# Attention and two MLPs in one kernel: the inverse root of the mean square of the first tokens, taken in columns of 128 rows

## The diff under test

The mean square of 384 tokens is now a tile of 128 rows and 3 columns, one token for each element, made by three matmuls with one column of `onesm` as the moving operand. VectorE adds the epsilon while it reads it; ScalarE takes `Ln` and then `Exp` with scale -0.5; VectorE makes one Newton step on the 128x3 tile and writes three 128x128 diagonal matrices into `SQ[:, 1]`; one TensorE matmul of 384 columns with `onesm` spreads them over all partitions, and VectorE copies that into a buffer of its own, `RI`, which GpSimd reads. ScalarE's table set for logarithm and exponential is loaded at the start. The squares of `c` 1 wait for the spreading matmul of `c` 0 (`bc_done`), where they waited for GpSimd's multiplications.

```diff
@@ -37,8 +37,8 @@
 T_LAG, V_LAG, O_LAG = 2, 3, 4
 ALL = B * STEPS
 
-SQ_STEPS, MS_STEP, ROOT_STEP = ((5, 6, 7, 10), (1, 2, 5, 6)), (14, 8), (15, 10)
-RINV = 4
+SQ_STEPS, MS_STEP, BC_STEP = ((5, 6, 7, 10), (1, 2, 5, 6)), (14, 8), (18, 12)
+GROUPS_OF_ROWS = CH // P
 
 def q_block(u):
 
@@ -144,6 +144,8 @@
         ST = sb("ST", [P, 2, 7, 2 * P], F32)
         WU0 = sb("WU0", [P, 2, 7, 2 * P], F32R)
         SQ = sb("SQ", [P, 2, CH], F32)
+        RI = sb("RI", [P, CH], F32)
+        RT = sb("RT", [P, 4, CH // P], F32)
         onesm = sb("onesm", [P, P], F32)
         gcol = sb("gcol", [P, KT], F32)
         eps = sb("eps", [P, 1], F32)
@@ -182,7 +184,8 @@
         SW = sb("SW", [P, 2, SCW], F32)
         BK = pb("BK", [P, 8, BANK], F32)
         WU = (WU0, WU1)
-        MS = BK[:, 7, P:P + CH]
+        MS = BK[:, 7, P:P + CH // P]
+        RB = BK[:, 7, P:P + CH]
         MW = [BK[:, j, 0:CH] for j in (1, 5)]
         ROWS = HF[:, 8:12].rearrange("p a f -> p (a f)").rearrange("p (r f) -> p r f", f=DM)
 
@@ -226,7 +229,8 @@
         wu0_hi = sem("wu0_hi"); wu0_lo = sem("wu0_lo"); xc0_hi = sem("xc0_hi"); xc0_lo = sem("xc0_lo")
         onesm_set = sem("onesm_set")
         sq_done = sem("sq_done"); sq_sum = sem("sq_sum"); ms_done = sem("ms_done"); ms_read = sem("ms_read")
-        rms_done = sem("rms_done"); rinv_done = sem("rinv_done"); xn_done = sem("xn_done"); xg_done = sem("xg_done")
+        ln_done = sem("ln_done"); guessed = sem("guessed"); newton = sem("newton"); diag_done = sem("diag_done")
+        bc_done = sem("bc_done"); rinv_done = sem("rinv_done"); xn_done = sem("xn_done"); xg_done = sem("xg_done")
         sqw_done = sem("sqw_done"); sqw_sum = sem("sqw_sum"); msw_done = sem("msw_done")
         rmsw_done = sem("rmsw_done"); rinvw_done = sem("rinvw_done"); xnw_done = sem("xnw_done")
         s_done = sem("s_done"); wu_hi = sem("wu_hi"); wu_lo = sem("wu_lo")
@@ -414,11 +418,11 @@
 
             def norm(c):
 
-                pool.wait_ge(rinv_done, RINV * (c + 1))
+                pool.wait_ge(rinv_done, c + 1)
                 for t in range(KT):
                     pool.wait_ge(xg_done, KT * c + t + 1)
                     x = X[:, t, c * CH:(c + 1) * CH]
-                    pool.tensor_tensor(x, x, SQ[:, 0], ALU.mult).then_inc(xn_done, 1)
+                    pool.tensor_tensor(x, x, RI[:], ALU.mult).then_inc(xn_done, 1)
 
             def first_split(j):
 
@@ -560,15 +564,18 @@
                     act.nop(nofuse=True)
                 act.activation(SQ[:, min(t, 1)], X[:, t, bass.ds(c * CH, CH)], ACT.Square).then_inc(sq_done, 1)
 
-            def root(c):
+            def guess_root(c):
+
                 act.wait_ge(ms_read, c + 1)
-                act.activation(SQ[:, 0], SQ[:, 0], ACT.Sqrt, bias=eps[:, 0:1]).then_inc(rms_done, 1)
+                act.activation(RT[:, 1], RT[:, 0], ACT.Ln).then_inc(ln_done, 1)
+                act.wait_ge(ln_done, c + 1)
+                act.activation(RT[:, 2], RT[:, 1], ACT.Exp, scale=-0.5).then_inc(guessed, 1)
 
             def batch(b, first=False, last=False):
                 for n in range(STEPS):
                     c = b - 1
-                    if c in (0, 1) and n == ROOT_STEP[c]:
-                        root(c)
+                    if c in (0, 1) and n == MS_STEP[c] + 1:
+                        guess_root(c)
                     for hh in range(2):
                         if n >= T_LAG or not first:
                             evacuate(b, n - T_LAG, hh)
@@ -581,9 +588,10 @@
                             act.wait_ge(onesm_set, 2)
                             act.wait_ge(o_evac, b * STEPS - (0 if c == 0 else 3))
                             if c:
-                                act.wait_ge(xn_done, KT)
+                                act.wait_ge(bc_done, 1)
                         square(c, SQ_STEPS[c].index(n))
 
+            act.preload_act_table_set("natural_log_exp_and_others")
             act.wait_ge(qk_in[0], 2 * 16)
             for hh in range(2):
                 act.activation(KA[:, 0, hh], Kraw[:, 0, hh], ACT.Copy).then_inc(k_first, 1)
@@ -807,10 +815,21 @@
                 dve.wait_ge(sq_done, c * KT + t + 1)
                 dve.tensor_tensor(SQ[:, 0], SQ[:, 0], SQ[:, 1], ALU.add).then_inc(sq_sum, 1)
 
-            def rinv(c, i):
-                cols = slice(i * CH // RINV, (i + 1) * CH // RINV)
-                dve.wait_ge(rms_done, c + 1)
-                dve.reciprocal(SQ[:, 0, cols], SQ[:, 0, cols]).then_inc(rinv_done, 1)
+            def refine_root(c):
+
+                ms, work, y = RT[:, 0], RT[:, 3], RT[:, 2]
+                dve.wait_ge(guessed, c + 1)
+                dve.tensor_tensor(work, y, y, ALU.mult).then_inc(newton, 1)
+                dve.wait_ge(newton, 4 * c + 1)
+                dve.tensor_tensor(work, work, ms, ALU.mult).then_inc(newton, 1)
+                dve.wait_ge(newton, 4 * c + 2)
+                dve.tensor_scalar(work, work, -0.5 * DM, 1.5 * DM, ALU.mult, ALU.add).then_inc(newton, 1)
+                dve.wait_ge(newton, 4 * c + 3)
+                dve.tensor_tensor(work, work, y, ALU.mult).then_inc(newton, 1)
+                dve.wait_ge(newton, 4 * c + 4)
+                for g in range(GROUPS_OF_ROWS):
+                    dve.tensor_scalar(SQ[:, 1, g * P:(g + 1) * P], ident[:], work[:, g:g + 1], None, ALU.mult
+                                      ).then_inc(diag_done, 1)
 
             def batch(b, first=False, last=False):
                 for n in range(STEPS):
@@ -827,13 +846,18 @@
                         c = b - 1
                         if c in (0, 1) and n == MS_STEP[c] and hh == 0:
                             dve.wait_ge(ms_done, c + 1)
-                            dve.tensor_copy(SQ[:, 0], MS).then_inc(ms_read, 1)
+                            dve.tensor_scalar(RT[:, 0], MS, RMS_EPS, None, ALU.add).then_inc(ms_read, 1)
+                        if c in (0, 1) and n == BC_STEP[c] and hh == 0:
+                            dve.wait_ge(bc_done, c + 1)
+                            if c:
+                                dve.wait_ge(xn_done, KT)
+                            dve.tensor_copy(RI[:], RB).then_inc(rinv_done, 1)
                     if c in (0, 1):
                         for t in range(1, KT):
                             if n == SQ_STEPS[c][t] + 1:
                                 add_square(c, t)
-                        if ROOT_STEP[c] < n <= ROOT_STEP[c] + RINV:
-                            rinv(c, n - ROOT_STEP[c] - 1)
+                        if n == MS_STEP[c] + 2:
+                            refine_root(c)
 
             for hh in range(2):
                 dve.wait_ge(q_hi, hh + 1)
@@ -1044,7 +1068,13 @@
 
             def mean_square(c):
                 pe.wait_ge(sq_sum, (c + 1) * (KT - 1))
-                pe.matmul(MS, onesm[:], SQ[:, 0], start=True, stop=True).then_inc(ms_done, 1)
+                for g in range(GROUPS_OF_ROWS):
+                    last = pe.matmul(MS[:, g:g + 1], SQ[:, 0, g * P:(g + 1) * P], onesm[:, 0:1], start=True, stop=True)
+                last.then_inc(ms_done, 1)
+
+            def broadcast(c):
+                pe.wait_ge(diag_done, GROUPS_OF_ROWS * (c + 1))
+                pe.matmul(RB, onesm[:], SQ[:, 1], start=True, stop=True).then_inc(bc_done, 1)
 
             def batch(b, first=False, last=False):
                 for n in range(STEPS):
@@ -1053,11 +1083,16 @@
                     if c in (0, 1) and n == MS_STEP[c]:
                         pe.wait_ge(o_evac, b * STEPS + n - V_LAG - 1)
                         mean_square(c)
+                    if c in (0, 1) and n == BC_STEP[c]:
+                        pe.wait_ge(o_evac, b * STEPS + n - V_LAG - 1)
+                        broadcast(c)
                     if n >= T_LAG or not first:
                         transposes(b, n - T_LAG, 0)
                     scores(b, n, 1)
                     if c in (0, 1) and n == MS_STEP[c]:
                         pe.wait_ge(ms_read, c + 1)
+                    if c in (0, 1) and n == BC_STEP[c]:
+                        pe.wait_ge(rinv_done, c + 1)
                     if n >= T_LAG or not first:
                         transposes(b, n - T_LAG, 1)
                     if n >= V_LAG or not first:
```

## The computation

```python
# attention: q, k, v [4, 8, 576, 64], s [4, 8, 576]
scores = q @ k.T / 8, causal; plus min(-(cum_i - cum_j), 0), cum = cumsum(max(s, 0))
x = softmax(scores) @ v, heads side by side            # [2304, 512]
# first MLP, d_ff 1536
rms = np.sqrt(np.mean(x * x, axis=-1, keepdims=True) + 1e-06)
xn = x / rms * rms_g
y = (silu(xn @ w_gate) * (xn @ w_val)) @ w_out
# second MLP, d_ff 2048
h = y @ w_in
out = (h - np.tanh(h)) @ w_out2
```

## Baseline

| | value |
|---|---|
| median of 3 runs | 1053.72 us (1052.88 to 1057.49) |
| the profiled execution: its time / its span | 1055.79 us / 1054.0 us |
| PE busy | 1008.6 us, 96% |
| PEld busy (weight loads, beside PE) | 918.6 us, 87% |
| DVE busy | 758.3 us, 72% |
| ACT busy | 547.9 us, 52% |
| POOL busy | 607.1 us, 58% |

### Its profile

How to read it: one execution, slowest core, us unless ns; L and a number is a source line. 1 busy time by engine, 2 the same in 40 slices (tenths; PEclk the granted TensorE clock), 3 DMA queues, 4 the chain that set the end, 5 groups by cost and what they waited for, 6 DMA issues and landing times.

```text
span 1054.0 us, 18065 instructions
## 1 busy us (share of the span) xinstructions
PE 1008.6 (96%) x6084; PEld 918.6 (87%) x6084; DVE 758.3 (72%) x1517; ACT 547.9 (52%) x1161; POOL 607.1 (58%) x580
## 2 busy tenths in 40 slices
PE   5999888999999999999999999999999999999998
PEld 4776656777999999999999999999889998899887
DVE  6778767776889767888767665689665886568643
ACT  5667657675554455543544444555454554455432
POOL 6975667892877326776238882189313982069300
PEclk9999889999999999999999999999999999999999
DMA  8344423320222212212112222122223222141112
GB/s 259 111 125 133 121 84 120 119 79 22 70 72 65 76 51 71 80 61 81 61 60 81 61 81 66 55 81 71 70 61 120 80 71 62 48 140 61 50 60 90
DMA packets 48099, 87.75 MB, mean 83 GB/s; under 512 B 5166, under 2 KB 14382, under 8 KB 48010
## 3 DMA queue, kind: packets, MB, share of 16 engines
q1 hardware_dynamic: 48010, 86.60, 26.5%
HBM read 77.28 MB, written 4.87 MB: 78 GB/s over the span
## 4 chain that ended last, share of the span: by engine, by line
PE 79%; DVE 5%; issue 2%; ACT 1%; POOL 0%; DVEq 0%; ACTq 0%
PE BK L1071 24%; PE BK L1072 24%; PE BK L1073 24%; PE OP L1040 2%; PE TP L1024 2%; PE SC L1009 1%; DVE HS L916 1%; DVE PR L769 1%; DVE X L802 1%; PE SC L1010 1%; DVE WD L909 0%; DVE PT L791 0%; ACT WD L665 0%; PE BK L1127 0%; ACT PR L533 0%
## 5 line engine op out<-in xcount | busy, mean ns | idle before, releaser
L1071 PE MATMUL BK<-XC,WU 128*128 128x384 f32 x840 | 283.8, 338 | 1.3 <-DVE T L879 0.7
L1073 PE MATMUL BK<-XC,WU 128*128 128x384 f32 x840 | 282.4, 336 | 0.0
L1072 PE MATMUL BK<-XC,WU 128*128 128x384 f32 x840 | 282.3, 336 | 0.0
L861 DVE TENSOR_TENSOR WU<-ST,WU 128x512 fp32r<-128x512 f32 x177 | 181.2, 1028 | 0.0
L391 POOL TENSOR_TENSOR ST<-ST 128x256 f32<-128x256 f32 x60 | 62.4, 1039 | 176.9 <-DMA ST<-in_w_up 176.5
L1071 PEld LDWEIGHTS BK<-XC,WU 128*128 128x128 f32 x840 | 157.5, 188 | 3.9 <-issue 2.2
L1072 PEld LDWEIGHTS BK<-XC,WU 128*128 128x128 f32 x840 | 157.6, 188 | 0.3
L1073 PEld LDWEIGHTS BK<-XC,WU 128*128 128x128 f32 x840 | 157.5, 188 | 0.0
L909 DVE TENSOR_TENSOR WD<-WR,WD 128x512 fp32r<-128x512 f32 x84 | 68.2, 812 | 114.3 <-ACT WD L665 114.2
L665 ACT ACTIVATE WD<-WR 128x512 fp32r<-128x512 f32 x84 | 53.0, 631 | 171.3 <-PE BK L1073 171.3
L609 ACT ACTIVATE WU<-ST 128x512 fp32r<-128x512 f32 x177 | 116.5, 694 | 0.4 <-POOL ST L393 0.4
(11 more groups left out here) (110 smaller groups left out, 2047.1 us busy)
## 6 DMA issues: line engine op xcount, KB each, us to landing
ST<-in_w_up SPq DMA_DIRECT2D x120, 256.0 KB, 2.8
WR<-in_w_down SPq DMA_DIRECT2D x84, 256.0 KB, 2.6
Kraw<-in_kT SPq DMA_DIRECT2D x16, 576.0 KB, 4.3
Qraw<-in_qT SPq DMA_DIRECT2D x16, 576.0 KB, 6.2
out_rows<-HF SPq DMA_DIRECT2D x18, 256.0 KB, 2.2
QO<-QA SPq DMA_DIRECT2D x15, 288.0 KB, 6.8
Vt<-in_v SPq DMA_DIRECT2D x16, 256.0 KB, 3.0
Vt<-in_v SPq DMA_DIRECT2D x16, 32.0 KB, 2.0
```

The source lines that it names most:

```text
L861: dve.tensor_tensor(WU[u % 2][:, 1, cols], ST[:, u % 2, cols], WU[u % 2][:, 0, cols].bitcast(F32), ALU.subtract).then_inc(wu_lo, 1)
L1071: pe.matmul(dst, w(0), x(0), start=start, stop=False, skip_group_check=skip_group_check)
L1072: pe.matmul(dst, w(0), x(1), start=False, stop=False, skip_group_check=skip_group_check)
L1073: return pe.matmul(dst, w(1), x(0), start=False, stop=stop, skip_group_check=skip_group_check)
```

## Expected

The prediction took TensorE to bound the kernel where the change acts. About 13.7 us removed against 3.8 us added left 9.9 us net, less 1.9 us for clock lost again: 1045.8 us, between 1041 and 1051.5 us.

## Measured

About level: a run takes 0.34% less time than it did.

| | before | after |
|---|---|---|
| median of 8 runs each | 1055.03 us (1052.88 to 1057.49) | 1051.53 us (1049.01 to 1053.26) |
| ratio of after to before | | 0.9966, 95% interval 0.9950 to 0.9982 |
| span of the profiled execution | 1054.0 us | 1049.3 us |

The change makes the kernel 3.5 us faster, a third of a per cent. The forecast was 1045.8 us, within 1041 to 1051.5 us; the measured time lies 0.03 us above the range. The forecast set out from the 1053.72 us of three runs and meant a gain of 8 us; the eight runs of the kernel before have their median 1.3 us higher, and the gain is less than half of the forecast one.

What follows compares the result with a forecast made beforehand.

Steps and rivals of the forecast that it cites:

- What the change should take away: In attention: table loads in both halves and ScalarE's wait for GpSimd go, 4.7 + 4 + 5.0, about 13.7 us.
- four table loads: Root and exponentials in attention: loads of 1.28 us go, with TensorE's gaps and lower clock, 4.7 and about 4 us.
- the squares' wait for GpSimd's multiplications: Before the second half's first square: ScalarE's 5.7 us wait goes, giving TensorE 2.4 us idle and 2.6 us clock.
- What the spreading adds: Each half: spreading matmul 0.84 us, copy wait 1.2 us, narrow matmuls 0.3 us more, reading wait 0.5 us less; 3.8 us total.
- The small VectorE steps replace longer reciprocals there and cost TensorE nothing: VectorE's small steps in each half of attention, in place of longer reciprocals: no cost to TensorE.
- The stated way to the other side: In attention: automatic table loads stay, broadcast waits lower the clock, 3.8 us added in full, 1057 us; slower by over 0.5%: 0.03.

## Afterwards

### Why the prediction was wrong

The main cause of the missing gain is the new work on VectorE: four instructions of a Newton step on 128x3 elements and three diagonals of 128x128 behind it, in each half. They are called the chain here. In the second half some of these instructions waited for GpSimd's to end, so that the chain took 5.3 us, and TensorE waited behind it. With the second half's chain moved to a place where GpSimd had nothing to do, and all work kept, the chain took 1.5 us and the kernel took 1045.54 us, 6.0 us less than the 1051.53 us of the change.

**What the change should take away: right, in mechanism and in size.** The forecast counted four table loads, with TensorE's idle gaps and lower clock behind them, at 8.7 us. With the root replaced by an exponential and nothing else changed, the kernel before took 1045.28 us, 9.6 us less than the 1054.84 us of its own runs beside it. The Trainium skill, "ScalarE: Activation LUTs", section "What ACT_TABLE_LOAD costs", gives about 1283 ns for a load, and the trace agrees with 1283 ns; its further 1.38 us of draining is not seen here, since the load began 0.01 us after the instruction before it had ended, and the root 1.30 us after the load began. The forecast counted the squares' wait for GpSimd's multiplications at 5.0 us; with a buffer of its own for the reciprocal alone the kernel took 1050.27 us, 4.6 us less. Both together gave 13.2 us, against 13.7 us forecast.

**What the spreading adds: right by its pieces, too dear in sum.** The matmul that spreads the roots over the partitions and what comes with it were put at 1.9 us for each half, 3.8 us in all. In the first half the matmul took 0.91 us for the forecast 0.84, the wait for the copy 1.23 us for 1.2, and the narrow matmuls 0.75 us, less than the wide one instead of 0.3 us more. With the logarithm's guess spread by ScalarE's diagonals, and no Newton step, the kernel took 1042.61 us, 1.4 us more than the 1041.23 us with the root replaced, the buffer of its own and nothing spread; the runs of the former lie from 1039.85 to 1045.62 us, so no more is shown than that the spreading is cheap.

**"The small VectorE steps replace longer reciprocals there and cost TensorE nothing": this step failed.** The term was put at nothing; it came to 8.9 us, which is what was gained when the chain was taken from VectorE altogether (1042.61 us). The Newton instructions take 0.16 to 0.18 us each, the three diagonals 0.68 us together, when nothing is in their way. In the second half they stood beside GpSimd's preparation of the next pair of heads, and there the chain held VectorE for 5.3 us, TensorE idled 5.64 us, and its granted clock was 0.51 and 0.81 in the 20 us from 160 to 180 us. Moved to a place where GpSimd was busy again, the chain took 5.4 us, with other instructions in it the long ones, TensorE idled 4.44 us, and the kernel took 1051.5 us. So 6.0 of the 8.9 us hang on the place; the other 2.9 us are within the scatter of the two kernels' runs.

What was swapped was not long work for short work but one kind of instruction for another. The eight reciprocals of before took 741 to 745 ns each, although four of them ran while GpSimd was at work; they never waited. The multiplications of two tiles in SBUF and the `tensor_scalar` that came in their place wait for GpSimd's instruction to end. The trace of before had shown it in a row that the forecast passed over: an addition of squares in SBUF (`L808`) took 582 ns at the median and 2203 ns once, when it began 0.03 us after a subtraction of GpSimd; it ended 0.42 us after the subtraction did, and TensorE idled 1.61 us for it. The rows are of the kernel before, a reciprocal and the addition on VectorE, each with what GpSimd did, and then TensorE:

```profile
114.82 0.74 DVE L813 RECIPROCAL SQ<-SQ 128x96 f32<-128x96 f32 x1
114.19 2.27 POOL L413 TENSOR_SCALAR X<-X,gcol 128x384 f32<-128x384 f32 x4 [0.23 <-issue]
...
154.12 2.20 DVE L808 TENSOR_TENSOR SQ<-SQ 128x384 f32<-128x384 f32 x1
154.09 1.81 POOL L429 TENSOR_TENSOR XC<-X,XC 128x768 fp32r<-128x768 f32 x1
156.47 0.88 PE L1047 MATMUL BK<-SQ,onesm 128*128 128x384 f32 x2 [1.61 <-DVE SQ L808]
```

The Trainium skill, "SBUF — State Buffer", section "Who interferes with whom", says that an instruction of VectorE with two SBUF inputs, or in a mode that uses both its ports, shares a port with GpSimd, and that the later one is blocked until the other's instruction ends. By that rule the chain would have waited, and the trace agrees to within 0.03 us: ends at 157.95 and 159.45 against GpSimd's 157.94 and 159.42.

**Why a wait of 4 us cost more than 4 us.** In the first half the chain met GpSimd too, took 2.6 us and was followed by no gap on TensorE above 0.6 us until the spreading matmul. In the second half it was twice as long. There the minima stood behind the chain, ScalarE's exponentials waited 4.94 us for the minima, and TensorE for both, 5.64 us, with the lower clock on top. That VectorE had some time to spare, enough for the first chain and not for the second, is a reading of these rows that no run tested. Over 95 to 190 us the granted clock was 0.91 before, 0.89 after, and 0.98 with the chain at its quiet place. Of the difference between the last two 1.7 us arise from 105 to 110 us, ahead of the chain and with the same instructions (0.66 against 1.00), so one execution of each says only roughly what the chain costs in clock.

**The range.** The central forecast, 1045.8 us, is close to the 1045.54 us of the kernel with the chain at a quiet place, but that is in part luck: the chain still cost some 2.9 us there, for which the forecast had nothing, while the spreading came 2.4 us cheaper than its 3.8 us, and the starting value was 1.3 us low. The range of 1041 to 1051.5 us had no room for a new wait that costs more than it replaces. The stated way to the other side was that the table loads stay and new gaps open behind the spreading; the loads went, and the new gap opened behind VectorE instead.

**What stays open.** In the two profiled executions the kernel after was 2.66 us ahead at the end of attention, 0.6 us of that from before 35 us, where nothing in the change acts, but 4.7 us ahead at the end. The other two microseconds arise in the MLPs, where nothing was changed and the work is the same; the executions of one kernel lie up to 4.6 us apart, and no run was made to find the cause.

### What to carry to other kernels

Before small instructions are put on VectorE, look at what GpSimd does in the same microseconds and at where their operands lie: an instruction of three elements a partition can last as long as GpSimd's instruction beside it, and several in a chain can wait one after another. Price a chain by its worst neighbour and not by its number of elements, and where it stands ahead of work that the critical engine needs, put it where GpSimd is idle or give it to ScalarE. And count a gap on TensorE by its length and by the lower clock that may follow it: here four table loads, 5.1 us of ScalarE, were worth 9.6 us.

### What the runs showed of the hardware

- A VectorE instruction of 128x3 elements took 0.16 us alone and up to 1.35 us beside GpSimd; a 128x128 `tensor_scalar` took 273 ns at the least and 1497 ns at the most. Where the two were compared, the small ones that waited ended within 0.03 us of GpSimd's instruction. One that began 0.02 us ahead of GpSimd's was not held.
- Not every VectorE instruction waits: reciprocals from SBUF to SBUF kept to 741 to 745 ns and copies of 128x384 from PSUM to 0.56 us with GpSimd at work.
- Behind the idle gap of 5.64 us TensorE ran at 0.50 from 165 to 170 us; shorter gaps were at times followed by a lower clock and at times not. From 105 to 110 us, behind a gap of 0.82 us, it was 0.66 after the change and 1.00 in the kernel with the chain at a quiet place, with the same instructions up to there; it was 1.00 in the kernel before, behind a gap of 1.20 us. Which of them it is could not be read from the length of the gap.
- `Exp`, `Ln`, `Square` and `Copy` ran in attention from one table, loaded at 0.73 us: after the change the next table load comes at 256.24 us, behind attention.
